# Keys of the first four jobs turned by VectorE and their increments moved behind two up projections

## The diff under test

For the first four jobs the keys are turned as in the later jobs: VectorE turns blocks of 32x32 (now in three instructions a job), the result goes to the DRAM scratch and comes back. TensorE's `keys` and ScalarE's `keys_out` are gone. The increments of jobs 0 and 1 stand behind the second up projection, those of jobs 2 and 3 behind the third one and the first down projection; VectorE's `state` follows them, in its tiles 2 and 3. Eight idle products are added in the opening. The values of jobs 2 and 3 lie in other tiles, and the load of job 3's waits until the fourth job's queries are scaled.

```diff
-    IDLE = [6, 3]
+    IDLE = [6, 3, 4, 4]
-            return (3, 3, 6, 6)[j] if j < B else begin[j + 1] % 2
+            return (3, 3, 4, 4)[j] if j < B else begin[j + 1] % 2
 # load_v
+                    elif j == 2:
+                        sp.wait_ge(s_["sums_done"], B)
+                    elif j == 3:
+                        sp.wait_ge(s_["pc_ready"], B)
 # store_keys, load_keys: now for every job
+                sp.wait_ge(s_["turned"], j + 1)
+                sp.dma_start(kt_d[j % 2], turned(j)).then_inc(s_["kT_kept"], 16)
+                sp.wait_ge(s_["kT_kept"], 16 * (j // 2 * 2 + 2 if j < B else j + 1))
 # SyncE, iteration
+                if k == 1:
+                    load_keys(2)
+                    load_keys(3)
+                if k == 2:
+                    load_v(4)
 # SyncE, opening
             load_v(2)
-            load_v(3)
             load_w(1)
             load_f(4)
             load_w(2)
+            load_v(3)
             load_k(4)
             load_q(4)
             load_w(3)
-            load_v(4)
+            store_keys(0)
+            store_keys(1)
             load_k(5)
             load_q(5)
+            load_keys(0)
+            load_keys(1)
+            store_keys(2)
+            store_keys(3)
             load_f(5)
 # ScalarE, inverse_decay
+                if j == B:
+                    act.wait_ge(s_["kT_kept"], 32)
+                if j == B + 1:
+                    act.wait_ge(s_["kv_done"], 3)
 # VectorE, turned_keys, j < B
+                    nc.vector.transpose(new[:, 0::2, :, :], kt[:, j % 2, 0::2, :].rearrange("p n (c b) -> p n b c", b=4))
+                    for n in (1, 3):
+                        swapped = kt[:, j % 2, n, :].rearrange("p (h c b) -> p b h c", h=2, b=4)[:, :, ::-1, :]
+                        ins = nc.vector.transpose(new[:, n, :, :], swapped)
 # VectorE, iteration
+                if k == 2:
+                    state(0)
+                    state(1)
+                if k == 3:
+                    state(2)
+                    state(3)
 # VectorE, opening
             first_queries(0)
+            turned_keys(0)
+            first_cap(3)
             first_keys(1)
             first_queries(1)
-            first_cap(3)
             mask(0)
             first_keys(2)
             first_queries(2)
             mask(1)
+            turned_keys(1)
             first_keys(3)
...
             weights_lo(1)
-            state(0)
-            state(1)
+            turned_keys(2)
             weights_lo(2)
-            state(2)
-            state(3)
+            turned_keys(3)
 # TensorE, increments
+                pe.wait_ge(kT_in[j % 2], 16 * (j // 2 + 1))
 # TensorE, down1
-                if t == 0:
-                    pe.wait_ge(s_["s_ready"], B)
 # TensorE, iteration, behind up1(k) and down1(k - 2)
+                if k in (1, 2):
+                    for j in (0, 1) if k == 1 else (2, 3):
+                        increments(j)
 # TensorE, opening
             scores(0)
-            keys(0)
+            idle_products(IDLE[2], 0)
             sums(3)
             scores(1)
-            keys(1)
             values(0)
-            keys(2)
+            idle_products(IDLE[3], 0)
             scores(2)
             values(1)
-            keys(3)
             scores(3)
-            increments(0)
             values(2)
             values(3)
-            increments(1)
-            increments(2)
-            increments(3)
```

More of the change, by code:

```diff
@@ L133, in attention_ffn @@
         mx_row = fb[0:1, 0, 0, 0:R]
-        turned = fb[:, 1, :, :].rearrange("p n t -> p (n t)").rearrange("p (b n c) -> p b n c", b=4, n=NP)
         zb, o = place(0, 4, N)
@@ L149, in a_bank @@
             return 5 if j in (1, 3) else 2
-        def k_bank(j):
-            return j % 2
         def y_bank(j):
@@ L161, in a_before @@
             return j - 2 if j <= 4 else j - 1
-        def ps_k(j):
-            return ps[:, k_bank(j), 0:NP * R].rearrange("p (n r) -> p n r", r=R)
         def ps_y(j):
@@ L198, in attention_ffn @@
             exped inv_f scanned logged p_ready ends_kept kt_ready gp_ready qp_ready qt_ready pc_ready
-            kT_done kT_out turned kT_kept kt_zeroed a_done a_out y_done kv_done s_added s_ready
+            turned kT_kept kt_zeroed a_done a_out y_done kv_done s_added s_ready
             mx_kept mx_out mx_in mx_reduced flag_ready
@@ L252, in f_rows, with turned @@
             return (fb if j < 2 else eb)[:, j % 2, :, :].rearrange("p n t -> p (n t)")[:, 0:NP * R]
-        def key_rows(j):
-            return ktT[:, j % 2, 0:NP * R].rearrange("p (n r) -> p n r", r=R)
+        def turned(j):
+            place = {1: eb[:, 0, :, :], 3: mb[:, 1, :, :]}.get(j, fb[:, 1, :, :])
+            return place.rearrange("p n t -> p (n t)")
         def key_block(j, i):
@@ L260, in v_rows @@
         def v_rows(j):
-            return gb[:, j - 2, :].rearrange("p (h c) -> p h c", c=DV) if j in (2, 3) else vb[:, j % 2, :, :]
+            if j in (2, 3):
+                return (eb if j == 2 else pb)[:, 1, :, :].rearrange("p n t -> p (n t)").rearrange("p (h c) -> p h c", c=DV)
+            return vb[:, j % 2, :, :]
         def downs(k):
@@ L323, in load_v @@
                         sp.wait_ge(s_["y_done"], j - 1)
-                        sp.wait_ge(s_["kv_done"], min(j - 1, NJ - B))
+                        sp.wait_ge(s_["kv_done"], j - B + 1 if j < B + 2 else min(j - 1, NJ - B))
+                    elif j == 2:
+                        sp.wait_ge(s_["sums_done"], B)
+                    elif j == 3:
+                        sp.wait_ge(s_["pc_ready"], B)
                     t = C * (j // B)
@@ L328, in store_keys @@
             def store_keys(j):
[L329 to L332, removed]
+                sp.wait_ge(s_["turned"], j + 1)
+                if j >= 2:
+                    sp.wait_ge(kT_in[j % 2], 16 * (j // 2))
+                sp.dma_start(kt_d[j % 2], turned(j)).then_inc(s_["kT_kept"], 16)
             def load_keys(j):
-                sp.wait_ge(s_["kT_kept"], 16 * (j - B + 1))
-                sp.wait_ge(s_["kv_done"], j - 1)
+                sp.wait_ge(s_["kT_kept"], 16 * (j // 2 * 2 + 2 if j < B else j + 1))
+                if j >= 2:
+                    sp.wait_ge(s_["kv_done"], j - 1)
                 sp.dma_start(ktT[:, j % 2, :].rearrange("p (i x) -> p i x", i=4),
@@ L499, in decayed_keys @@
                 pool.wait_ge(s_["scanned"], j - B + 1)
[L500 to L503, removed]
+                pool.wait_ge(s_["turned"], min(j - 1, NJ - B))
                 pool.wait_ge(s_["a_done"], j - 1)
@@ L560, in decay @@
                 act.wait_ge(s_["pc_ready"], j - 1)
+                if j == B + 1:
+                    act.wait_ge(s_["kv_done"], B)
                 nc.scalar.activation(pb[0:R, j % 2, :, :], e, ACT.Exp, scale=-1.0).then_inc(s_["p_ready"], 1)
                 nc.scalar.activation(ends[0:R, j, :], mb[0:R, j % 2, :, C - 1], ACT.Copy).then_inc(s_["ends_kept"], 1)
[L564 to L568, removed]
             def x1_hi(j):
@@ L648, in iteration @@
                     decay(j)
-                if (j := job(k, -4, 0)) is not None:
-                    inverse_decay(j)
                 t = k - NT
@@ L653, in iteration @@
                     weights_hi(u)
+                if (j := job(k, -4, 0)) is not None:
+                    inverse_decay(j)
                 if 0 <= t - 6 and (t - 6) % NF == NF - 1:
@@ L689, in _ @@
             ends_out(1)
-            keys_out(0)
             first_growth(3)
             first_decay(3)
-            keys_out(1)
             x1_hi(0)
@@ L701, in _ @@
             weights_hi(1)
-            keys_out(2)
-            keys_out(3)
             weights_hi(2)
@@ L767, in first_keys @@
                     dve.wait_ge(s_["kt_zeroed"], 1)
-                wait(dve, s_["kT_done"], j - 1)
+                wait(dve, s_["turned"], j - 1)
                 wait(dve, s_["a_done"], j - 1)
@@ L784, in scan @@
                 dve.wait_ge(s_["ends_kept"], j - 1)
+                if j == B + 1:
+                    dve.wait_ge(s_["kT_kept"], 16 * B)
                 for n in range(NP):
@@ L806, in turned_keys @@
                 dve.wait_ge(s_["kt_ready"], j + 1)
[L807 to L810, removed]
+                if j < 2:
+                    dve.wait_ge(s_["sums_done"], j + 2)
+                if j == 2:
+                    dve.wait_ge(s_["kT_kept"], 32)
+                if j == 3:
+                    dve.wait_ge(s_["ends_kept"], B)
+                if j >= B:
+                    dve.wait_ge(s_["kT_kept"], 16 * j)
+                new = turned(j).rearrange("p (b n c) -> p n b c", b=4, n=NP)
+                if j >= B:
+                    nc.vector.transpose(new, kt[:, j % 2, :, :].rearrange("p n (c b) -> p n b c", b=4)).then_inc(s_["turned"], 1)
+                else:
+                    nc.vector.transpose(new[:, 0::2, :, :], kt[:, j % 2, 0::2, :].rearrange("p n (c b) -> p n b c", b=4))
```

(17 more changed lines are left out.)

## The program it belongs to

```python
B, H, S, D = 4, 8, 768, 48           # attention
f = 1 / (1 + exp(-f_logit))
for t in range(S):
    state = f[:, :, t, :, None] * state + einsum('bhd,bhde->...', k[:, :, t], v[:, :, t])   # outer product k x v
    y[:, :, t] = einsum('bhd,bhde->bhe', q[:, :, t], state)
x = y as 3072 tokens x 384           # then two layers, d_ff = 2048
h = x @ w_in;  x = relu(h)**2 @ w_out
h = x @ w_in2; x = (h * tanh(softplus(h))) @ w_out2
```

## The kernel as it stood

| what | value |
|---|---|
| median of three runs | 878.16 us |
| time of the profiled execution | 878.69 us |
| span of its trace | 877.0 us |
| TensorE busy | 866.4 us, 99% |
| VectorE busy, whole span / 30 to 50 us | 70% / 18.77 of 20 us |
| ScalarE busy, whole span | 67% |
| TensorE busy in 25 to 30 us | 2.67 of 5 us |
| granted clock, 10 to 15 / 15 to 20 / 20 to 100 us | 0.84 / 0.82 / 1.00 |
| DMA share, 20 to 25 / 25 to 30 / 30 to 35 us | 0.85 / 0.04 / 0.83 |
| v_tok loads, median from issue to landing | 4.2 us |

### Profiler output for the unedited kernel

One profiled execution on the slowest core, in us unless ns is written; L12 is line 12 of the kernel. 1 busy time (PEld: TensorE's weight loads), 2 busy tenths in 40 slices (PEclk: granted clock), 3 DMA queues, 4 the chain that ended last, 5 costly groups with the idle time before them and its releaser, 6 DMA issues.

```text
span 877.0 us, 16149 instructions
## 1 busy us (share of the span) xinstructions
PE 866.4 (99%) x6202; PEld 718.4 (82%) x6202; DVE 611.7 (70%) x1070; ACT 584.5 (67%) x1006; POOL 61.9 (7%) x72
## 2 busy tenths in 40 slices
PE   7899999999999999999999999999999999999998
PEld 6788888888888888888888888888888888888886
DVE  6889545555545454431343899998898898898886
ACT  5776554554555546443666887987877877877874
POOL 1122111112111111100000000000000000000000
PEclk9999999999999999999999999999999999999999
DMA  9566432224223221200333201101001001000001
GB/s 243 173 189 195 127 105 68 69 84 133 93 68 105 68 69 45 82 2 1 109 93 106 72 19 37 37 1 37 36 1 37 37 1 36 37 1 1 36 1 37
DMA packets 35842, 59.01 MB, mean 67 GB/s; under 512 B 3186, under 2 KB 12146, under 8 KB 35762
## 3 DMA queue, kind: packets, MB, share of 16 engines
q1 hardware_dynamic: 35762, 57.95, 21.5%
HBM read 44.30 MB, written 13.63 MB: 66 GB/s over the span
## 4 chain that ended last, share of the span: by engine, by line
PE 98%; DMA 1%; issue 0%; SPq 0%; ACT 0%; DVE 0%; ACTq 0%; DVEq 0%
PE ps L1103 45%; PE ps L1120 45%; PE ps L1075 2%; PE ps L1047 2%; PE ps L1071 2%; DMA work<-fkq 1%; PE ps L1093 1%; PE ps L1031 0%; SPq L295 0%; PE ps L1022 0%; PE ps L1025 0%; SPq L308 0%; ACT work L529 0%; ACT work L568 0%; SPq L317 0%
## 5 line engine op out<-in xcount | busy, mean ns | idle before, releaser
L1103 PE MATMUL ps<-xs,w_hi 128*128 128x512 f32 x1152 | 357.5, 392 | 0.0
L1103 PEld LDWEIGHTS ps<-xs,w_hi 128*128 128x128 f32 x1152 | 214.5, 188 | 45.0 <-issue 0.2
L1103 PE MATMUL ps<-xs,w_lo 128*128 128x512 f32 x576 | 224.3, 389 | 0.0
L1120 PE MATMUL ps<-g_hi,w_hi 128*128 128x512 f32 x576 | 224.1, 389 | 0.0
L1120 PE MATMUL ps<-g_lo,w_hi 128*128 128x512 f32 x576 | 224.1, 389 | 0.0
L1120 PE MATMUL ps<-g_hi,w_lo 128*128 128x512 f32 x576 | 224.1, 389 | 0.0
L868 DVE TENSOR_TENSOR g_lo<-gb,g_hi 128x512 fp32r<-128x512 f32 x96 | 67.9, 708 | 198.7 <-ACT gb L594 198.3
L589 ACT ACTIVATE rb<-ps 128x512 f32<-128x512 f32 x96 | 57.4, 597 | 168.8 <-PE ps L1103 168.8
L1103 PEld LDWEIGHTS ps<-xs,w_lo 128*128 128x128 f32 x576 | 108.1, 188 | 22.9
L1120 PEld LDWEIGHTS ps<-g_hi,w_lo 128*128 128x128 f32 x576 | 108.1, 188 | 22.5
L1120 PEld LDWEIGHTS ps<-g_hi,w_hi 128*128 128x128 f32 x576 | 108.1, 188 | 22.4
(11 more groups left out here) (84 smaller groups left out, 736.5 us busy)
## 6 DMA issues: line engine op xcount, KB each, us to landing
work<-fkq SPq DMA_DIRECT2D x68, 224.0 KB, 3.9
stage<-w SPq DMA_DIRECT2D x24, 384.0 KB, 3.1
work<-v_tok SPq DMA_DIRECT2D x22, 256.0 KB, 4.2
x_scratch<-yo SPq DMA_DIRECT2D x6, 768.0 KB, 4.6
xs<-x_scratch SPq DMA_DIRECT2D x6, 768.0 KB, 4.5
out<-work SPq DMA_DIRECT2D x17, 256.0 KB, 2.1
kt_scratch<-work SPq DMA_DIRECT2D x16, 256.0 KB, 2.7
work<-kt_scratch SPq DMA_DIRECT2D x16, 256.0 KB, 4.6
```

The lines of the kernel that those rows point to most:

```text
L1103: ins = nc.tensor.matmul(bank, w[:, f, k * P:(k + 1) * P], xs[:, half, part, k, :], start=k == 0 and i == 0, stop=k == KT - 1 and i == 2)
L1120: ins = nc.tensor.matmul(ps[:, 5 + d, :], w[:, f, cols], g[:, slot, :], start=f == 0 and i == 0, stop=f == NF - 1 and i == 2)
```

## Measured

Run time went up by 0.54%.

The changed kernel took 883.01 us (median of 8 runs, 881.72 to 884.67) against 877.88 us for the kernel before (median of 8). The ratio is 1.0054, 95% interval 1.0037 to 1.0071: slower by about half a per cent.

A forecast was written before the change was run, and what follows sets the result against it. TensorE was taken to bound the kernel, hardly pausing from 29.78 us. It would finish the first down projection and all four increments at 39.5 us instead of 38.0, 1.5 us later: 879.5 us, range 875.5 to 883.5.

The forecast's parts named there:

- the stand for the last keys: TensorE at the increments of jobs 2 and 3, from 35.9 us: a wait of 2.6 us for their keys.
- The head start: Opening on TensorE: the first up projection starts at about 26.7 us, 3.1 us earlier than before.
- the terms given, 20.6, 4.2, 1 and 1.1 us: Opening: job 3's queries end at about 20.6; its values' load 4.2, values 1, splitting 1.1 us.
- the keys land at about 38.5 us: Job 3's keys: turned by VectorE to about 31 us, then store 2.7 us and load 4.6 us.
- The wait for the first pair: Increments of jobs 0 and 1 on TensorE, before 35.9 us: 1.0 us of work counted, no wait for keys.
- 39.5 was forecast: TensorE done with the increments of jobs 2 and 3: keys at about 38.5 us plus 1.0 us of increments.
- The rival: VectorE, 18.77 of 20 us busy from 30 to 50 us, falls behind: 884 us; slower by over 0.5% had 0.17.

## Afterwards

### Why the prediction was right or wrong

The prediction said 879.5 us, 1.5 us slower, within 875.5 to 883.5. The time was 883.01 us against 877.88: slower, inside the range but at its upper end, and 5.1 us slower, over three times the forecast. Slower by over 0.5%, which is what came, had been given a chance of 0.17. The direction was right, and so was the place of the loss, the stand for the last keys; that the time fell inside the range owes more to the range's width than to the sum.

**Main cause.** The keys of the first four jobs now make a trip through DRAM, in two pairs one behind the other, and TensorE stands at its end with its clock halved afterwards. The second job's keys were turned at 17.5 us and the first job's at 10.2 us, but their stores were issued only at 20.9 and 21.3 us, behind the load of job 3's values in SyncE's order, which waited until 19.1 us for that job's queries, and took until 27.4 us. The loads took until 32.1 us. Job 3's store was issued at 32.2 us, as soon as the load of job 1's keys had landed and freed the half of the scratch that both use, and its load landed at 40.3 us. TensorE had come to these increments at 37.1 us and left them at 41.2 us. With nothing but SyncE's order of these stores and loads changed, all stands for keys went away and the kernel took 880.59 us, 2.4 us less by the medians; the ratios, 1.0039 (1.0024 to 1.0055) against 1.0054 (1.0037 to 1.0071), overlap, but in the traces, too, the fifth up projection came 2.4 us sooner. With that order, one pair of increments a tile later and the clock kept up by idle products it took 878.79 us, 1.0013 (1.0000 to 1.0026) of the kernel before.

**The head start.** Forecast: the first up projection at 26.7 us, 3.1 us sooner (the terms given, 20.6, 4.2, 1 and 1.1 us, add up to 26.9). Measured: 25.81 us, 3.97 us sooner. The chain was the one forecast, job 3's values behind job 3's queries, but the queries did not move back to 20.6 us behind a turning: they ended at 18.97 us, 0.8 us sooner than before. Two parts of the change that the sum left out had come first. VectorE bounds job 3's decay earlier (at 10.06 us, before at 12.42), and TensorE's clock was full where the kernel before had half clock. Job 3's sums, in the kernel before and then in the changed kernel, show both:

```profile
13.47 2.05 PE L1031 MATMUL ps<-rb,work 128*112 128x128 f32 x8 [1.60 <-ACT work L529]
```

```profile
11.50 1.13 PE L1043 MATMUL ps<-rb,work 128*112 128x128 f32 x8
```

How much each part gives by itself is not shown.

**The stand.** Forecast: TensorE waits 2.6 us for the last keys. Measured: 2.67 us in two stands. Right in size, partly by luck: TensorE arrived 1.2 us later than forecast and the keys landed 1.8 us later. The step that was mis-sized is "the keys land at about 38.5 us". It took the medians of the whole run, 2.7 us for the store and 4.6 us for the load, and nothing between them. VectorE had job 3's keys turned at 31.1 us, as forecast. But the store could be issued only 1.0 us later, when the first pair's load had landed; it took 2.1 us, the load was issued 0.5 us behind it, and took 5.6 us: 40.3 us. The wait for the first pair was put at nothing; that pair's store had taken 6.1 us, issued two at a time beside loads of job 3's values, of weights and of later jobs, with the DMA engines 0.7 to 1.0 busy.

**The clock.** The step that was missing: every product was reckoned at full clock. TensorE was busy for only 6.2 of the 10 us from 15 to 25 us, and the granted clock was 0.51 from 25 to 30 us; after the stand it was 0.66 from 40 to 45 us. Why it fell the first time stays open: in the kernel with only the increments of jobs 2 and 3 a tile later, which is the same up to there, TensorE was busy for 5.6 of those 10 us, with the same gaps, and the clock stayed at 1.00. From the first up projection on, products took 3.7 us longer than at full clock; job 3's values, just before, took 1.74 us where they took 1.08 in that other kernel. The first part of this, 2.0 us, did not count: with idle products in the gaps the clock was 1.00 there and the kernel took 882.13 us, its ratio 1.0052 (1.0032 to 1.0073) against the change's 1.0054 (1.0037 to 1.0071), since 1.2 us were then spent standing for the keys of jobs 0 and 1 as well and the third up projection began at 32.65 us, before at 32.79. The second part counts, because it follows the stand: 1.2 us in the fourth up projection and 0.5 us in the increments. So the sum closes: TensorE left these increments at 41.16 us where 39.5 was forecast, 1.7 us later, and lost 1.2 us more in the fourth up projection; 1.5 + 1.7 + 1.2 = 4.4 us, and at the fifth up projection the two traces differ by 4.3 us.

**The rival.** The strongest way to end slower was said to be VectorE falling behind, with later tiles waiting too. No run shows that. From the fifth up projection to the end both kernels take 833.8 to 833.9 us, and in the changed kernel VectorE was busy only 1.27 us between 35 and 40 us: it stood 2.96 us for ScalarE's part of the next weights, and ScalarE 1.59 us for their load. TensorE waited for VectorE's queries, for 1.45 and 1.0 us, only in the two runs that had both the later increments and the filled opening.

**The idle products.** The prediction gave the eight added idle products no weight. Without them the changed kernel took 885.65 us, 2.6 us more. No trace shows where; the full clock from 10 to 20 us, above, is a likely part of it.

The choice of engine bears on this as well. The Trainium skill, page "VectorE: DVE Perf Modes", section "The three transpose paths", says that VectorE's transpose turns 32x32 blocks on their own and not a whole 128x128, and its section "Rules for kernel authors" gives a 128x128 transpose to TensorE if the result may go to PSUM. This case agrees: the turning itself was cheap, about 1.3 us of VectorE a job, and the putting in place of the blocks cost a store and a load of 256 KB each, which took some 20 us for the four jobs from the first store to the last landing.

### What to carry to other kernels

Work taken off the bounding engine in exchange for a trip through DRAM is worth its time only if the trip ends before that engine needs the result; reckon the trip from the moment at which the issuing queue gets to it, with the transfers beside it, and not from medians over the whole run. Where a queue issues in program order, a wait for something unrelated in front of a store is part of the store's latency. Moving the store ahead adds no work, but it moves the traffic: here the values' load behind it then took 5.2 us instead of 3.7 in one trace. A sooner start of the bounding engine is not yet a gain: look for the next thing that it must wait for, and count what its clock does after the wait.

### What the runs showed of the hardware that was not expected

The clock turned a stand into a larger loss. After 1.91 and 0.76 us of standing, with little work between, the fourth up projection took 3.27 us against 2.04 us in the kernel before; after a stand of 3.4 us, in the run with the increments of jobs 2 and 3 a tile later, the third took 3.4 us. Yet in the kernel before, 1.3 and 1.4 us of idle time in its opening between 24 and 29 us were followed by a granted clock of 1.00, while 1.6 us before 13.5 us were followed by half clock. And the same instructions met the clock differently: in the run just named, which differs from the changed kernel only behind the third up projection, the first two ran at 1.00, where the changed kernel had 0.51. In the traces of all three kernels with fourteen more idle products in the opening's gaps (five took 1.4 us) the clock was 1.00 from 15 to 35 us.

The same transfers took quite different times: the stores of the first pair of keys, issued at 21 us, had landed by 27.4 us in the changed kernel and by 29.1 us in that same run.
